# Passing the first batch's last tokens from the attention's result buffer to the mixing within SBUF, and a new order of folds, first norm and middle row

### What does this kernel compute?

```
attention (delta rule, per batch and head, t = 0..767):
    y[t]  = q[t] @ state
    state = state + beta[t] * outer(kn[t], v[t] - kn[t] @ state)      # kn = k / |k|
x = y with the heads side by side                                      # (4, 768, 384)
mixing:
    u  = x + real(fft over tokens and over the 384 values of x)
    un = (u - mean(u)) / sqrt(var(u) + 1e-6)
    x2 = u + relu(un @ w_ch1) @ w_ch2                                  # 384 -> 1536 -> 384
gated:
    h  = relu(x2 @ w_in); u, v = halves of h
    out = (u * (w_spatial @ norm(v) + b)) @ w_out
```

### Which lines change?

On SP, the two token loads of `first_batch` read the rows of `y_sb[:, 0]` in SBUF, odd partitions to one tile and even ones to the other. They are issued as soon as `y_ok` is at 45, ahead of `results(5, 0)`. Chunk 4 is issued after `results(5, 3)`, then `load_tokens(0)`, behind a wait for the store of `results(5, 0)`. In DVE's second fold the differences are made after `cos_ok`, with `un[:, 0]` as a spare buffer. The middle row's product has a place of its own in PE's queue: in bank `ps_e`, after `pq_ok` of r = 0, in batch 0 between `columns(0, 1)` and `columns(0, 2)`, later between `result(b, 1, 0)` and `result(b, 1, 1)`. Its copy, `middle`, is called on DVE in `mirror(b, 0)`, and `columns(b, 2)` waits for it. In batch 0 `mirror`, `norm` and the split of chunk 4 come ahead of `sums(0, 1)`.

```diff
--- before.py
+++ after.py
@@ -210,8 +210,9 @@
                 if g == G - 2:
                     tokens_ahead(sp)
             weights_ahead(sp)
+            sp.wait_ge(y_ok, STEPS - NB + 1)
+            first_batch(sp, y_sb[:, 0].rearrange("p r h e -> p (r h e)"))
             results(G - 1, 0)
-            first_batch(sp)
             for b in range(1, NB):
                 results(G - 1, b)
 
@@ -716,7 +717,7 @@
         ps_d = [bank("ps_d0"), bank("ps_d1")]
         ps_e, ps_o = bank("ps_e"), bank("ps_o")
         ps_dft = [ps_e, ps_o]
-        ps_edge = ps_o[0:1, 0:J]
+        ps_edge = ps_e[0:1, 0:J]
         pieces = sum(len(upward(t, S)) for t in range(TT))
 
         tab_in, cols_in = sem("tab_in"), sem("cols_in")
@@ -750,28 +751,37 @@
             s = stage[:, c % NS]
             return s if c < DT else s.rearrange("p (f n) -> p f n", n=D)
 
-        def folds(eng, n0, count, tiles):
+        def folds(eng, n0, count, tiles, spare=None):
+
 
             lo, mir, z = x_in_sb[:, 0, tiles], x_in_sb[:, 1, tiles], half[:, tiles]
-            z2, a, low = (x.rearrange("p j (h d) -> p j h d", h=2) for x in (z, mir, lo))
+            z2, a, low = (x.rearrange("p j (h d) -> p j h d", h=2) for x in (z, mir if spare is None else spare, lo))
             xc, xs = x_cos[:, :, tiles], x_sin[:, :, tiles]
 
             def done(n):
                 eng.wait_ge(count, n0 + n)
 
+            def differences():
+                eng.tensor_tensor(lo, lo, mir, ALU.subtract).then_inc(count, 1)
+
             eng.tensor_tensor(z, lo, mir, ALU.add).then_inc(count, 1)
-            eng.tensor_tensor(lo, lo, mir, ALU.subtract).then_inc(count, 1)
-            done(2)
+            if spare is None:
+                differences()
+            k = 2 if spare is None else 1
+            done(k)
             eng.tensor_tensor(a[:, :, 0], z2[:, :, 0], z2[:, :, 1], ALU.add).then_inc(count, 1)
             eng.tensor_tensor(a[:, :, 1], z2[:, :, 0], z2[:, :, 1], ALU.subtract).then_inc(count, 1)
-            done(4)
+            done(k + 2)
             eng.tensor_tensor(xc[:, 0, :, 1:MC], a[:, :, 0, 1:MC], a[:, :, 0, HD - 1:QD - 1:-1],
                               ALU.add).then_inc(count, 1)
             eng.tensor_tensor(xc[:, 1, :, 1:MC], a[:, :, 1, 1:MC], a[:, :, 1, HD - 1:QD - 1:-1],
                               ALU.subtract).then_inc(count, 1)
             eng.tensor_copy(xc[:, :, :, 0], a[:, :, :, 0].rearrange("p j h -> p h j")).then_inc(count, 1)
-            done(7)
+            done(k + 5)
             eng.sem_inc(cos_ok, 1)
+            if spare is not None:
+                differences()
+                done(7)
             eng.tensor_tensor(z2[:, :, 0], low[:, :, 0], low[:, :, 1], ALU.add).then_inc(count, 1)
             eng.tensor_tensor(z2[:, :, 1], low[:, :, 0], low[:, :, 1], ALU.subtract).then_inc(count, 1)
             done(9)
@@ -819,10 +829,12 @@
             for c in range(NS):
                 load_weights(sp, c)
 
-        def first_batch(sp):
-            sp.wait_ge(att["y_out"][0], 16 * last_group + 16)
-            for place, source in token_pieces(0)[XE:XD]:
-                sp.dma_start(place, source).then_inc(x_in, 16)
+        def first_batch(sp, results):
+
+            sp.dma_start(x_in_sb[1:ROWS[2], 1, 2], results[1:P:2]).then_inc(x_in, 16)
+            sp.dma_start(x_in_sb[0:ROWS[3], 1, 3], results[0:P:2]).then_inc(x_in, 16)
+
+        def later_weights(sp):
             sp.wait_ge(w_lo, 1)
             load_weights(sp, NS)
 
@@ -831,6 +843,8 @@
             pool.memset(x_in_sb[:, :, 2:KT], 0.0).then_inc(x_zero, 1)
 
         def sync(sp):
+            later_weights(sp)
+
             def load_x(b):
                 for place, source in token_pieces(b):
                     sp.dma_start(place, source).then_inc(x_in, 16)
@@ -847,6 +861,7 @@
                     sp.wait_ge(x2_ok, b * TT + (2 * r + c + 3))
                     sp.dma_start(x2_scr[b, 2 * r + c], x2_sb[:, c]).then_inc(x2_out[c], 16)
 
+            sp.wait_ge(att["y_out"][0], 16 * last_group + 16)
             load_tokens(0)
             sp.wait_ge(w_lo, 2)
             load_weights(sp, NS + 1)
@@ -1013,20 +1028,22 @@
 
                 if r == 0:
                     pe.wait_ge(spec_ok, b * 2 + 2)
-                if r == 1:
-                    pe.wait_ge(edge_ok, b + 1)
                 if r == 2:
                     pe.wait_ge(pq_ok, b * R + 1)
+                    pe.wait_ge(edge_ok, b + 1)
                 for q, (x, tab) in enumerate(((spec_c, cd_sb), (spec_s, sd_sb))):
                     for c in range(2):
                         last = pe.matmul(ps_dft[r % 2][:, J * q + NJ * c:J * q + NJ * c + NJ],
                                          x[:, c, P * r:P * r + P], tab[:, c], start=True, stop=True)
                 last.then_inc(dft_done, 1)
-                if r == 0:
-                    for c in range(2):
-                        last = pe.matmul(ps_edge[:, NJ * c:NJ * c + NJ], edge[:, c:c + 1], cd_sb[:, c], start=True,
-                                         stop=True)
-                    last.then_inc(edge_done, 1)
+
+            def middle(b):
+
+                pe.wait_ge(pq_ok, b * R + 1)
+                for c in range(2):
+                    last = pe.matmul(ps_edge[:, NJ * c:NJ * c + NJ], edge[:, c:c + 1], cd_sb[:, c], start=True,
+                                     stop=True)
+                last.then_inc(edge_done, 1)
 
             def turn(b, r):
                 pe.wait_ge(un_ok, b * R + (r + 1))
@@ -1081,7 +1098,10 @@
                 if not last_batch:
                     columns(b + 1, 0)
                     columns(b + 1, 1)
-                result(b, 1, 0, 1)
+                result(b, 1, 0)
+                if not last_batch:
+                    middle(b + 1)
+                result(b, 1, 1)
                 hidden(b, 2)
                 if not last_batch:
                     columns(b + 1, 2)
@@ -1090,8 +1110,10 @@
 
             spectrum(0, 0, ps_e, ps_o, True)
             spectrum(0, 1, ps_h[0], ps_h[1], True)
-            for r in range(R):
-                columns(0, r)
+            columns(0, 0)
+            columns(0, 1)
+            middle(0)
+            columns(0, 2)
             turn(0, 0)
             pe.wait_ge(w_lo, DT)
             with pe.Fori(0, B - 1) as b:
@@ -1176,6 +1198,7 @@
                 last = dve.tensor_tensor(u[:, t, JH:D], x_tok[:, t, JH:D], pmq[:, s, JM:0:-1], ALU.add)
                 if r == 0:
                     last.then_inc(row_ok, 1)
+                    middle(b)
                     dve.wait_ge(edge_ok, b + 1)
                     dve.wait_ge(row_ok, b + 1)
                     dve.tensor_tensor(u[0:1, t, 0:JH], x_tok[0:1, t, 0:JH], edge_row[:, 0:JH], ALU.add)
@@ -1257,7 +1280,6 @@
                 if not last:
                     dve.wait_ge(u_ok, b * R + 3)
                     sums(b + 1, 0)
-                    middle(b + 1)
                     sums(b + 1, 1)
                     mirror(b + 1, 0)
                     norm(b + 1, 0)
@@ -1275,17 +1297,16 @@
             folds(dve, 0, fold_dve, slice(0, 2))
             first_weights_split()
             dve.wait_ge(x_in, 16 * XL)
-            folds(dve, FOLDS, fold_dve, slice(2, KT))
+            folds(dve, FOLDS, fold_dve, slice(2, KT), un[:, 0])
             dve.wait_ge(att["y_done"], att["steps"])
             split(DT)
             spectrum(0, 0, ps_e, True)
             spectrum(0, 1, ps_h[0], True)
             sums(0, 0)
-            middle(0)
-            sums(0, 1)
             mirror(0, 0)
             norm(0, 0)
             weights(NS)
+            sums(0, 1)
             dve.wait_ge(u_ok, 1)
             sums(0, 2)
             turned(0, 0)
```

### What did one profiled run look like?

The page is one execution under the profiler, slowest core; times in us unless marked ns, Lnnn a source line. Parts: engine busy times, 40 slices in busy tenths (PEclk is TensorE's granted clock), DMA queues, the critical chain, the costliest instruction groups (busy, mean ns, idle before and its releaser), DMA issues. The chain is left out here.

```text
span 936.4 us, 24637 instructions
## 1 busy us (share of the span) xinstructions
PE 847.4 (91%) x10634; PEld 820.0 (88%) x10634; DVE 462.5 (49%) x1082; ACT 309.2 (33%) x664; POOL 198.6 (21%) x167
## 2 busy tenths in 40 slices
PE   6378888999985999999999999998889999999998
PEld 5368887899875899999999999997779999999897
DVE  4999987889066554434334423321562342432421
ACT  4246464675641221122111211111451341331421
POOL 3123113032100804400620000000122132232221
PEclk9857889797776899999999999999799999999999
DMA  9410515224254030012000101000620010000001
GB/s 377 132 40 29 191 43 177 70 78 149 69 193 142 4 118 18 12 57 67 17 17 19 48 17 62 18 18 22 219 98 32 25 50 26 25 0 25 26 1 51
DMA packets 31161, 65.13 MB, mean 70 GB/s; under 512 B 3481, under 2 KB 25314, under 8 KB 29538
## 3 DMA queue, kind: packets, MB, share of 16 engines
q1 hardware_dynamic: 31074, 63.85, 20.0%
HBM read 47.06 MB, written 14.16 MB: 65 GB/s over the span
## 5 line engine op out<-in xcount | busy, mean ns | idle before, releaser
L1042 PE MATMUL m_ps_h<-m_unt_hi,m_w_hi 128*128 128x256 f32 x432 | 122.2, 283 | 2.0 <-DVE m_unt_lo L1222 2.0
L1042 PE MATMUL m_ps_h<-m_unt_lo,m_w_hi 128*128 128x256 f32 x432 | 121.6, 281 | 0.0
L1042 PE MATMUL m_ps_h<-m_unt_hi,m_w_lo 128*128 128x256 f32 x432 | 121.5, 281 | 0.0
L1228 DVE SCALAR_TENSOR_TENSOR m_h_lo<-m_ps_h,m_h_hi 128x512 fp32r<-128x512 f32 x72 | 49.8, 691 | 108.0 <-ACT m_h_hi L948 108.0
L948 ACT ACTIVATE m_h_hi<-m_ps_h 128x512 fp32r<-128x512 f32 x72 | 43.1, 598 | 180.2 <-PE m_ps_h L1042 180.1
L1042 PE MATMUL m_ps_d<-m_w_hi,m_h_hi 128*128 128x384 f32 x288 | 98.4, 342 | 0.0
L1042 PE MATMUL m_ps_d<-m_w_lo,m_h_hi 128*128 128x384 f32 x288 | 97.3, 338 | 0.0
L1042 PE MATMUL m_ps_d<-m_w_hi,m_h_lo 128*128 128x384 f32 x288 | 97.1, 337 | 0.0
L1042 PEld LDWEIGHTS m_ps_h<-m_unt_hi,m_w_hi 128*128 128x128 f32 x432 | 82.0, 190 | 2.5 <-DVE m_unt_lo L1222 2.4
L1042 PEld LDWEIGHTS m_ps_h<-m_unt_hi,m_w_lo 128*128 128x128 f32 x432 | 83.2, 193 | 0.0
L1042 PEld LDWEIGHTS m_ps_h<-m_unt_lo,m_w_hi 128*128 128x128 f32 x432 | 82.0, 190 | 0.0
(11 more groups left out here) (205 smaller groups left out, 1951.1 us busy)
## 6 DMA issues: line engine op xcount, KB each, us to landing
kq<-kq_g SPq DMA_DIRECT2D x12, 1024.0 KB, 8.0
v_in<-v_g SPq DMA_DIRECT2D x6, 768.0 KB, 9.5
k_in<-k_g SPq DMA_DIRECT2D x6, 768.0 KB, 11.0
x_scr<-y_sb SPq DMA_DIRECT2D x24, 192.0 KB, 1.8
stage<-w_ch SPq DMA_DIRECT2D x6, 768.0 KB, 8.4
x_scr<-m_x_sb SPq DMA_DIRECT2D x24, 192.0 KB, 1.9
g_x<-x_scr SPq DMA_DIRECT2D x24, 192.0 KB, 3.4
out<-g_y SPq DMA_DIRECT2D x24, 192.0 KB, 1.9
```

Source lines behind the costliest of these rows:

```text
L1042: last = pe.matmul(out, first[x], second[y], start=(k == 0 and m == 0), stop=(k == n - 1 and m == 2))
L1228: dve.scalar_tensor_tensor(h_lo[:, 2 * g:2 * g + 2].rearrange("p f t -> p (f t)"), ps_h[g % 2][:, :], 0.0, h_hi[:, 2 * g:2 * g + 2].rearra ...
```

### How long did it take before?

| what | value |
|---|---|
| time, median of 3 | 939.85 us (937.08 to 941.40) |
| profiled execution, its own time | 938.53 us |
| profiled execution, span from first to last instruction | 936.4 us |
| outside the span | 2.13 us |
| PE busy | 847.4 us, 91% |
| DVE, ACT, POOL busy | 462.5, 309.2, 198.6 us |
| mean granted clock of TensorE | 0.918 |

### What was predicted before the run?

PE, busy 91% of the time, was taken as the bound. Start 2.3, loop idle 4.5 and low clock 3.4 sum to 10.2; profiled 938.53 less 10.2 is 928.3, with 1.3 to the median 929.6 us, range 925.8 to 934.0.

### What happened to the run time?

Run time went down by 1.0%.

The changed kernel takes 931.0 us (median of 4, 930.1 to 933.43), the kernel before beside it 940.62 us (4 runs). The ratio is 0.9897, 95% interval 0.9864 to 0.9929: 9.6 us faster, where 10.2 were forecast, to a time of 929.6.

A forecast was written before the change was run, and what follows sets the result against it.

The forecast's parts named there:

- The +0.4: Start of batch 0: `x_tok` lands 0.4 us later, at 294.5, by chunk 4's issue time ahead of the tokens.
- my lower bound of -0.4: Start of batch 0: at best `x_tok` lands 0.4 us sooner, the two small loads being out of the way.
- Rival 2: Start of batch 0: chunk 4 ahead of the tokens costs its full delay, start gain 0, 931.9 us; chance 0.10.
- 2.3 forecast: Start of batch 0: PE's first large product, `hidden(0, 0)`, begins at 304.4, 2.3 us earlier.
- a gain at `hidden(0, 0)` reaches the end: PE is nearly without a gap from 306.73, so time gained there counts in full.
- 4.5 of idle: Loop, three later batches: PE's idle 1.5 us before `columns(b+1, 1)` goes, 4.5 us in all.
- 3.4 of low clock: Loop: the low clock after that idle goes in two of three batches, 1.7 us each; bounds 0 and 3.4.
- 4, the stuck DVE: Loop: DVE stuck in `mirror(b+1, 0)` delays the work behind it and PE idles, 944.6 us; chance 0.03.
- 3: Loop: the clock falls all the same, gain only 2.3 + 4.5, 933.0 us; chance 0.20.
- 1: Start of batch 0: `x_tok` isn't in the way, gain 4.8 + 4.5 + 3.4 = 12.7, 927.1 us; chance 0.12.
- The cap on it: Start of batch 0: usable gain held to 4.8 of 6 us, as POOL's fold for batch 1 isn't moved up.

The follow-up runs named there:

- middle row alone: The kernel before with only the middle row's product, bank and copy moved as in the change; loads, fold and first norm order stay: 933.18 us, ratio 0.9899.
- start alone: The changed kernel with the middle row's product, bank and copy put back as before: 943.44 us, ratio 0.9997.
- tokens split: The changed kernel with the 127-row piece of `x_tok` issued as 112 rows and 15: 927.7 us, ratio 0.9843.
- old fold: The changed kernel with DVE's second fold of batch 0 in its order before the change: 932.0 us, ratio 0.9875.
- old fold, split: The changed kernel with the 127-row token piece split and DVE's second fold in its old order: 927.36 us, ratio 0.9837.
- chunk 4 early: The changed kernel with chunk 4 issued behind `results(5, 0)` as before, not behind `results(5, 3)`: 929.07 us, ratio 0.986.
- second sums first: The changed kernel with `sums(0, 1)` ahead of `mirror(0, 0)` on DVE, as before the change: 928.75 us, ratio 0.9854.
- chunk 5 first: The changed kernel with the 127-row token piece split, and chunk 5's split on ACT and DVE moved ahead of `hidden(0, 0)`: 927.39 us, ratio 0.9843.

### Why was the prediction right, and where it was not?

**The order of the stages.** The fold, `spectrum(0, 0)` and `columns(0, 0)` came within 0.2 us of the forecast. That the fold would be followed by a wait for `x_tok` was right, to 0.2 us in place.

**The total.** That 9.6 stands beside 10.2 is in part luck. From the mark to the gated stage 8.8 were saved where 10.2 were forecast: 2.9 for 2.3 up to `hidden(0, 0)`, 5.9 for 7.9 after it. The other 0.8 of the 9.6 lies outside that stretch or in the scatter of the medians.

**The size of the wait for `x_tok`.** The +0.4 was right by luck, by two errors that cancel. I took it that chunk 4 ahead of the tokens would cost little, because the engines were full anyway. Moved back, it is worth 2.1 us. Before, POOL started 21.60 from the mark, and the kernel with the middle row alone, whose loads are those of before, waited for `x_tok` until 22.13; with everything but chunk 4's place as in the change it is 19.58. So in the changed start the tokens would come some 2 us sooner, far beyond my lower bound of -0.4, and the place of chunk 4 takes this again. That the loads within SBUF bring it, by freeing the queue, is likely but was not tried by itself. Rival 2 (full delay) was thus right in mechanism and near in price (2.1 for 2.8), and wrong in what it was set against.

**The gain at the start.** 2.3 forecast, 2.86 measured at `hidden(0, 0)`. By parts: the middle row alone gives 1.7 of them, the rest of the start adds 1.2. Of this hardly anything arrives: against the middle row alone, the whole change saves 0.2 from the mark to the gated stage. The term that my sum lacks is the collision behind `hidden(0, 0)`. DVE and POOL of after:

```profile
318.28 3.30 DVE L1147 TENSOR_TENSOR m_w_lo<-stage,m_w_hi 128x1536 fp32r<-128x1536 f32 x1
```
```profile
316.45 3.51 POOL L765 TENSOR_TENSOR m_x_in_sb<-m_x_in_sb 128x1536 f32<-128x1536 f32 x1
320.04 3.23 POOL L772 TENSOR_TENSOR m_x_in_sb<-m_half 128x768 f32<-128x768 f32 x1
```

The same subtraction takes 1.75 at the earlier trace rows, with POOL idle. Here it runs beside POOL's fold, which its own loads hold at 35.3 from the mark (35.07 before), so DVE's work moved up against it by 2.9 us. The operations meet in other pairs than before, the subtraction takes 3.30, and PE waits 1.15 for a low part and 0.99 in place of 0.4 for `turn(0, 1)`: 1.75 lost. I had written that a gain at `hidden(0, 0)` reaches the end.

The ten profiles tell more of this meeting. In each of them the subtraction ends 1.60 to 1.63 us after the end of the POOL operation that was under way at its start. POOL's next one, of 128 x 768 in nine of them, ends 1.68 to 1.72 after the subtraction in its turn, and takes 3.23 to 3.37 in place of 1.85. In these rows the two operations don't run side by side; the later one stands until the earlier is done. So the price is what is left of POOL's operation when DVE starts (all in us):

| kernel | POOL's fold after `hidden(0, 0)` | left of POOL's operation | subtraction took | PE waits for the low part | for `turn(0, 1)` |
|---|---|---|---|---|---|
| before | 1.07 | 0.46 | 2.06 | none | 0.36 |
| after | 4.16 | 1.68 | 3.30 | 1.15 | 0.99 |
| middle row alone | 3.19 | 0.14 | 1.75 | none | 0.93 |
| start alone | 3.93 | 1.21 | 2.84 | 0.69 | 1.00 |
| tokens split | 0.64 | 0.16 | 1.77 | none | 0.24 |
| old fold | 3.89 | 0.30 | 1.92 | none | 0.96 |
| old fold, split | 0.98 | 0.51 | 2.12 | none | 0.29 |
| chunk 4 early | 3.79 | 0.60 | 2.21 | none | 0.96 |
| second sums first | 3.39 | 1.00 | 2.61 | 0.30 | 1.02 |
| chunk 5 first | 0.87 | 0.48 | 2.10 | none | none |

The wait for the low part comes only where 1.0 us or more is left. The wait for `turn(0, 1)` is another matter. It is 0.93 with the subtraction at its 1.75, and goes with the start of POOL's fold: 0.93 to 1.02 where that comes 3.2 us or more after `hidden(0, 0)`, at most 0.36 where it comes within 1.1.

**The loop.** 4.5 of idle and 3.4 of low clock, 7.9 forecast. Measured 5.9 after `hidden(0, 0)`, and with the 1.75 of the collision 7.7. In the middle row alone it is 6.8: its low clock behind `hidden(0, 0)` lasts 1.1 us longer than before's, which costs 0.5, and `turn(0, 1)` is waited for 0.6 longer. With these it is 7.9. That the clock follows the wait is as good as shown: with the wait a low stretch of 3.4 us came in 5 of 6 batches (before and the start alone), without it in none of 24 (eight kernels). Whether idle time or the small matmuls around it are the cause was not separated; the two were removed together.

**Rivals.** 4, the stuck DVE, did not come: DVE waits 4.47 us in the row shown, and PE never waits in the loop for what stands behind it. 3 did not come. 1 is what the split piece makes true: 12.7 forecast below 939.85; it measured 0.9843, which is 14.8 us below 943.35. The cap on it, POOL's late fold, was too strict, because the split also lets `load_x(1)` go sooner: it is issued 12.0 from the mark in place of 15.0, and POOL's fold starts at 28.3.

### What carries over to other kernels?

A wait of 1.5 us among small products, with large ones behind it, cost more than 1.5 here: look at the granted clock behind each short hole, and move tiny products to where PE has just done something large. Before shortening a path to a product, look at what else meets there from another queue (here the tokens, one engine's long DMA and a bulk load put ahead of it), for the gain ends at the latest of them. And an engine that is moved up by 3 us meets other operations of its neighbour; here what was left of the neighbour's operation was lost, so the gain has to be read again behind the meeting.

### What did the runs show that was not expected?

- Two starts of `columns(0, 0)` 1.09 us apart led to starts of `mirror(0, 0)` 0.2 apart, and 1.0 us gained before a large product came back as 2.6 us more at 1.2 GHz. Most of the latter 1.0 came from the clock too. At the start of this mixing gains of 1 us can't be told from the moment at which the clock falls and returns, unless kernels with the same clock are compared.
- A subtraction of 128 x 1536 on DVE took between 1.75 and 3.30 us beside POOL, and in each of the ten profiles ended 1.6 us after POOL's operation under way; POOL's own next one of 128 x 768 went from 1.85 to between 3.23 and 3.37.
- The attention, the same in all kernels, reached the mark between 272.17 and 278.30 in ten profiled executions, more than the start of the mixing has to give.
